# Low halves of w_k made by VectorE instead of GpSimd in an attention, RWKV and mixer kernel

## What was changed

VectorE, and no longer GpSimd, makes the four low halves of w_k, at the end of slots 19, 24, 25 and 26, after its mix of that slot. GpSimd also loses the wait that stood ahead of each. A new semaphore, `wk_lo`, counts the four, and TensorE waits for it before its first product with w_k. The counts of `gw_lo` are adapted.

```diff
+POOL_SPLITS = SPLIT_SLOTS[:CT] + SPLIT_SLOTS[2 * CT:]
...
-        gw_hi, gw_lo = sem("gw_hi"), sem("gw_lo")
+        gw_hi, gw_lo, wk_lo = sem("gw_hi"), sem("gw_lo"), sem("wk_lo")
...
-                    if piece == "split" and slot - 1 in SPLIT_SLOTS:
+                    if piece == "split" and slot - 1 in POOL_SPLITS:
                         pool.wait_ge(mix_ready, 2 * CT + sum(at <= slot + MIX_PREV_LEAD for at in FIRST_MIX))
                         weight_lo(SPLIT_SLOTS.index(slot - 1))
...
-                    pe.wait_ge(gw_lo, (CT, 2 * CT, 2 * CT + FT)[(0, HIDDEN, VALUE).index(u)])
+                    if u == HIDDEN:
+                        pe.wait_ge(wk_lo, CT)
+                    else:
+                        pe.wait_ge(gw_lo, CT if u == 0 else CT + FT)
...
+            def wk_low(t):
+                dve.wait_ge(gw_hi, CT + t + 1)
+                nc.vector.tensor_tensor(wk[1][:, t, :], wk_raw[:, t, :], wk[0][:, t, :].bitcast(F32),
+                                        ALU.subtract).then_inc(wk_lo, 1)
+
             def gated_slot(slot):
+                if slot - 1 in SPLIT_SLOTS[CT:2 * CT]:
+                    wk_low(SPLIT_SLOTS.index(slot - 1) - CT)
                 if slot == 0:
```

## The computation

```python
def reference(...):
    # 1. attention, 4 batches x 8 heads, S = 576, D = 64, with a causal mask and a bias from cumulated sums of max(s, 0)
    attn_out = _attn_ref(q, k, v, s)
    x = attn_out.transpose(0, 2, 1, 3).reshape(4, 576, 512)
    # 2. channel mix: w_k is 512 x 1024, w_v 1024 x 512, w_r 512 x 512
    x_prev = x shifted by one row, zeros first
    xk = mu_k * x + (1.0 - mu_k) * x_prev
    xr = mu_r * x + (1.0 - mu_r) * x_prev
    k = np.maximum(xk @ w_k, 0.0)
    v = k * k @ w_v
    x = v / (1.0 + np.exp(-(xr @ w_r)))
    # 3. mixer: w_tok1, w_tok2 along the sequence, w_ch1, w_ch2 along the channels
    h = np.maximum(x.transpose(0, 2, 1) @ w_tok1, 0.0) @ w_tok2
    u = x + h.transpose(0, 2, 1)
    return u + np.maximum(u @ w_ch1, 0.0) @ w_ch2
```

## Baseline

| | before |
|---|---|
| median of 3 runs | 921.35 us (920.1 to 922.37) |
| profiled execution | 919.9 us, span 917.9 us |
| PE, busy in the span | 874.0 us (95%) |
| DVE | 506.4 us (55%) |
| POOL | 397.7 us (43%) |
| ACT | 378.8 us (41%) |
| chain that ended last | PE 75%, issue 8%, POOL 7%, DVE 4%, ACT 3% |
| 92 to 100 us | PE 4.57 us busy of 8, DVE 5.67, POOL 7.21, granted clock 1.00 |
| 100 to 108 us | PE 6.98 us busy of 8, DVE 3.42, POOL 7.76, granted clock 0.57 |

### Profiler output for the unedited kernel

One profiled execution on the slowest core, in us unless ns is written; L12 is line 12 of the kernel. 1 busy time (PEld: TensorE's weight loads), 2 busy tenths in 40 slices (PEclk: granted clock), 3 DMA queues, 4 the chain that ended last, 5 costly groups with the idle time before them and its releaser, 6 DMA issues.

```text
span 917.9 us, 16480 instructions
## 1 busy us (share of the span) xinstructions
PE 874.0 (95%) x5797; PEld 769.5 (84%) x5797; DVE 506.4 (55%) x1193; ACT 378.8 (41%) x950; POOL 397.7 (43%) x684
## 2 busy tenths in 40 slices
PE   5877789999999999999999999999999999999998
PEld 4766578998889988998899997888888888888898
DVE  3566657878868788777866754124322522342232
ACT  2567656566665575656734442111111112111111
POOL 4378986766867769677655606300000000000000
PEclk9999889999999999999999999999999999999999
DMA  4652212141231310413013114100110020010010
GB/s 103 196 157 65 66 40 54 33 97 40 60 84 27 92 52 27 101 38 86 1 61 140 46 58 158 52 0 1 46 52 1 24 75 1 1 47 1 1 46 24
DMA packets 79968, 51.74 MB, mean 56 GB/s; under 512 B 60240, under 2 KB 69072, under 8 KB 79888
## 3 DMA queue, kind: packets, MB, share of 16 engines
q1 hardware_dynamic: 79888, 50.70, 18.9%
HBM read 41.17 MB, written 9.51 MB: 55 GB/s over the span
## 4 chain that ended last, share of the span: by engine, by line
PE 75%; issue 8%; POOL 7%; DVE 4%; ACT 3%; DMA 1%; SPq 1%; DVEq 0%; POOLq 0%; ACTq 0%
PE psum L174 58%; PE psum L783 5%; PE psum L739 4%; PE psum L754 3%; POOL sq L662 2%; POOL v_hl L584 2%; ACT z L971 2%; PE psum L720 2%; DVE p_t L1175 1%; POOL z L598 1%; PE psum L764 1%; POOL k_lo L666 1%; PE psum L850 1%; DVE z L1157 1%; PE psum L875 1%
## 5 line engine op out<-in xcount | busy, mean ns | idle before, releaser
L1315 DVE SCALAR_TENSOR_TENSOR hid_lo<-psum,hid_hi 128x512 fp32r<-128x512 f32 (+1 forms) x60 | 38.3, 638 | 154.5 <-ACT hid_hi L1082 154.5
L1082 ACT ACTIVATE hid_hi<-psum 128x512 fp32r<-128x512 f32 (+1 forms) x60 | 33.4, 557 | 201.3 <-PE psum L174 201.3
L598 POOL TENSOR_SCALAR z<-cum_k,cum_qp 128x128 f32<-128x128 f32 (+4 forms) x160 | 92.9, 589 | 39.8 <-DMA cum_k<-cum_scratch 32.5
L971 ACT ACTIVATE z<-z,z_min 128x128 f32<-128x128 f32 (+4 forms) x160 | 95.4, 598 | 35.7 <-DVE z_min L1157 35.4
L174 PE MATMUL psum<-u_hi,c_hi 128*128 128x512 f32 (+1 forms) x240 | 90.3, 376 | 0.0
L174 PE MATMUL psum<-hid_hi,c_hi 128*128 128x512 f32 (+1 forms) x240 | 90.0, 375 | 0.0
L174 PE MATMUL psum<-hid_hi,c_lo 128*128 128x512 f32 (+1 forms) x240 | 88.6, 369 | 0.0
L174 PE MATMUL psum<-u_hi,c_lo 128*128 128x512 f32 (+1 forms) x240 | 88.6, 369 | 0.0
L174 PE MATMUL psum<-hid_lo,c_hi 128*128 128x512 f32 (+1 forms) x240 | 88.6, 369 | 0.0
L174 PE MATMUL psum<-u_lo,c_hi 128*128 128x512 f32 (+1 forms) x240 | 88.5, 369 | 0.0
L1157 DVE CUSTOM_DVE_ANT_0 z<-psum,z 128x128 f32<-128x128 f32 (+4 forms) x160 | 70.7, 478 | 24.8 <-PE psum L739 17.0
(11 more groups left out here) (131 smaller groups left out, 2170.1 us busy)
## 6 DMA issues: line engine op xcount, KB each, us to landing
cum_k<-cum_scratch SPq DMA_DIRECT2D x32, 288.0 KB, 3.7
q_raw<-in_q SPq DMA_DIRECT2D x32, 144.0 KB, 2.7
k_raw<-in_k SPq DMA_DIRECT2D x32, 144.0 KB, 3.0
mixed_scratch<-gate SPq DMA_DIRECT2D x32, 144.0 KB, 1.7
x_t<-mixed_scratch SPq DMA_DIRECT2D x8, 576.0 KB, 4.5
out<-o_sb SPq DMA_DIRECT2D x18, 256.0 KB, 2.0
v_raw<-in_v SPq DMA_DIRECT2D x32, 128.0 KB, 2.4
c_raw<-in_moe_w_ch SPq DMA_DIRECT2D x4, 768.0 KB, 6.5
```

What stands on the lines that cost most here:

```text
L598: done = nc.gpsimd.tensor_scalar(z_view(h, i), cum_k[0:r, h, 0:n], -1.0, cum_qp[0:r, i, h:h + 1], ALU.mult, ALU.add)
L971: nc.scalar.activation(w, w, ACT.Exp, bias=z_min[0:SIZE[i], h, i:i + 1], scale=-1.0, accum_out=z_sum[0:SIZE[i], p % 2, i, h:h + 1]).then_i ...
L1082: nc.scalar.activation(hid[f % 3][0][:, 0, 0:WIDTH[j]], s_bank[f % 2][:, 0:WIDTH[j]], ACT.Relu)\
L1315: nc.vector.scalar_tensor_tensor(lo, s_bank[f % 2][:, 0:WIDTH[j]], 0.0, hi.bitcast(F32), ALU.max, ALU.subtract).then_inc(hid_lo, 1)
```

## Timing with the edit

Slower: a run takes 0.79% more time than it did.

The kernel after takes 928.16 us (median of 7 runs, 924.07 to 931.50) against 921.35 us before (7 runs, 918.61 to 922.37). The ratio is 1.0079, with a 95% interval of 1.0057 to 1.0101: slower by 6.8 us. The 7 runs after spread over 7.4 us and the 7 before over 3.8 (46 later runs of the kernel before spread over 7.8), and the profiled execution is the slowest of the runs after, 931.5 us. So its trace shows one bad case, and a part of its 11.7 us of added span has to be told from the change by other runs.

A forecast was written before the change was run, and what follows sets the result against it. From 70 to 105 us a chain through ScalarE and VectorE feeds TensorE, which sets the time after 131 us. 1.2 + 2.5 + 1.2 - 2.2 + 1.2 = 3.9 us added gave 925.0 us, range 920.8 to 928.5.

The forecast's parts named there:

- Its term for GpSimd's work beside the long VectorE operations: Between 70 and 105 us: the moved VectorE operations run longer beside GpSimd, estimated from 0.52 grown to 1.65 us; +1.2 us.
- After 131 us TensorE sets the time, so a shift is carried to the end unchanged: From 131 us to the end: TensorE sets the time, so a shift made at 70 to 105 us stays unchanged.
- The first low half: Ahead of the p_t pair at 74.45 us, for which TensorE waits: VectorE's first added operation costs +1.2 us.
- The second and third: After VectorE's x_mix of 92.19 us, ahead of the z that the chain runs through: two added operations cost +2.5 us.
- The fourth at +1.2: After VectorE's x_mix of 96.85 us, ahead of another p_t: the fourth added operation costs +1.2 us.
- a standstill of VectorE and TensorE for GpSimd's mix: GpSimd reaches its x_mix sooner, so 2.2 us of the 2.40 us for which the chain stands still come back.
- GpSimd's freed time buys nothing: At wv_lo, 118.52 us: GpSimd's link in the chain begins after TensorE released it, so its freed time gains nothing there.
- a way to the other side: 100 to 108 us: shorter standstill keeps TensorE's clock at 1.00, not 0.57, saving up to 3 us; about 918.5 us; faster 0.10.

## Looking back

### Why the prediction was right in direction and too small

The main cause: the low halves of w_k became links of the chain that feeds TensorE through VectorE, in a stretch where GpSimd had made them beside the chain. With TensorE's idle gaps filled by spare transposes in both kernels, so that its clock stayed full, the chain from 70 to 125 us took 54.88 us with the change and 49.96 without: 4.9 of the 6.8 us that the kernel lost.

Two steps of the prediction failed. Its term for GpSimd's work beside the long VectorE operations, 1.2 us, measured 2.5. And its sum held nothing for TensorE's granted clock, which it named only as a gain of up to 3 us; the clock became lower, not higher. Step by step:

- "After 131 us TensorE sets the time, so a shift is carried to the end unchanged": right in the main only. In the profiled executions the first product with w_k's low half came 9.3 us later (152.1 against 142.8 us) and the end 11.7 us later. The 2.4 us between arose between 330 and 530 us with the clock full. With the gaps filled in both kernels 1.2 us arose there. No cause was sought; the prediction had nothing for it.
- The first low half, forecast at 1.2 us on the chain: 1.26 us.
- The second and third, forecast at 2.5 us and 1.2 for GpSimd beside them: 4.86 us. The 1.2 is the term of the sum that was mis-sized. The pair took 4.90 us, and 2.42 when GpSimd was made to wait until it was done, so GpSimd's work beside it costs 2.5 us. The forecast took its figure from one short operation (0.52 us grown to 1.65); the third low half, of 1.2 us, took 2.2 us longer beside a mix operation and four operations on v. The Trainium skill ("SBUF — State Buffer", section "Who interferes with whom") says that a VectorE instruction with two SBUF inputs contends with a GpSimd instruction that reads SBUF, and that the ports which the two share are an exclusive lock. The trace agrees: four operations on v took 1.95 us beside VectorE and 1.96 alone, while VectorE's took 3.46 instead of 1.21, and GpSimd's later operation in turn 1.77 instead of 0.79.
- The fourth at +1.2, against a standstill of VectorE and TensorE for GpSimd's mix, forecast to give back 2.2, together -1.0: the filled kernels show -1.18. The standstill did come back.
- "GpSimd's freed time buys nothing": right as far as 125 us. With it idle for 3 us at a time, the step behind took 24.28 us against 24.30.
- With the measured steps the direct sum is 1.26 + 4.86 - 1.18 = 4.9 us against the 3.9 forecast. This mends 1.0 of the 2.9 us that the forecast fell short.
- The clock was put down only as a way to the other side, with up to 3 us saved because the standstill at 96 us shrinks. It went against the change. The operation at 73 us doubled TensorE's gap there, 1.02 to 2.21 us. In the profiled execution the clock was then low (0.50) from 76 to 108 us; with that gap filled it stayed full from 76 to 92 us. Over all runs the mean granted clock was 0.982 with the change and 0.987 without. In the kernel before, 0.001 of mean clock went with 0.50 us, so 0.0044 is an estimated 2.2 us. At equal clock by that line the kernel after lies 5.1 us above the kernel before. That the two add up to the difference of the means (927.8 and 920.5 us) follows from how they are reckoned and confirms neither.
- It is the first low half that brings most of the clock's part, by that estimate: with it given back to GpSimd, and the other three left, the kernel took 924.77 us with a mean clock of 0.987. That is 3.4 us for an operation of 1.3. That kernel's clock fell too, behind a gap of 0.94 us, but in the one trace for a shorter time.

The theory that a good half of the loss is the clock fell: with the gaps filled in both, and the clock full, the chain's 4.9 us remain. The whole times of the two filled kernels still differ by 6.4 us (915.83 and 922.18), where that theory allowed 3. Filled gaps bring 4.3 to 6.0 us in the kernel after and 5.4 in the kernel before, so the clock costs both much, and these gains show no difference between them. The 2.2 us for the clock's difference is read from a line through runs and isolated by no edit; the kernel with the first low half given back is its best single support. The chain's 4.9, these 2.2 and the 1.2 to 2.4 that arose late make 8.3 us or more, over the 6.8 measured, so how the last 1.9 us divide between clock and late growth stays open. Open also is what the contention costs at the end: taking it away shortened the chain by 2.2 us, and the kernel by 2.35 us without filled gaps (the intervals overlap) and by none with them.

### What to carry to other kernels

Four operations that GpSimd does in 9.4 us beside the chain cost the kernel 6.8 us when VectorE, which needs 4.9 us for them alone, did them on the chain. Ask first whether the faster engine is itself on the chain at that place. A place where VectorE waits may be better than one ahead of an operation that others wait for (here it stood idle for 4.13 us behind 78 us), but no run tried one.

Price a VectorE operation with two inputs in SBUF by what GpSimd does beside it, and not by its time alone. Before trusting a filled gap as proof of what a change lost through the clock, fill the gaps of the kernel before as well: here that alone gave 5.4 us, and undid the proof.

### What the runs showed of the hardware

- The same 1.2 us subtraction of a 128x1024 tile on VectorE took 1.21, 1.34, 1.43 or 3.46 us, with different work of GpSimd beside it. VectorE's operations on z, which read PSUM, kept their 0.69 us in the same stretch.
- A run's time follows its mean granted clock: 0.50 us per 0.001, from 0.981 to 0.994 in 46 runs of the kernel before. At the lower level (1.2 GHz) twelve value products took 3.2 us against 1.81.
- The clock fell behind a gap of 0.94 us followed by one of 0.94, as well as behind 2.21 followed by 0.69. It stayed full behind 1.02 followed by 0.94 in the trace of the kernel before, so the length of the gap alone does not settle it. Once low it stayed so for 32 us in one execution although TensorE was busy for 25.8 us of them. The Trainium skill ("TensorE: Matmul & The Clock Gate", section "What's actually happening") says that the number of slow products at a kernel's start varies between executions of one kernel. No run here isolates a kernel's start, but the spread of 7.4 us in the runs of the kernel after goes with their clock (0.989 at 924.1 us, 0.974 at 931.5).
